# Squares of the keys kept in PSUM instead of in SBUF, in a fused attention and two-MLP kernel

## What was changed

The square is written over its PSUM bank as max(bank, 0) times the ReLU's copy in SBUF; rounding and low part read the bank. TensorE, and ScalarE's first copy of a step, now wait for the low parts instead of the ReLUs.

```diff
...
                 return [x[:, 2 * (g % 2) + f, :] for x in (SQH0, SQL0, SQ0)]
             return [x[:, 2 * g + f, :] for x in (SQH1, SQL1, SQ1)]
 
+        SQUARE_BANKS = (None, BANK_A, BANK_E, BANK_B, BANK_C)
+
         def gates_before(b, half):
             return HT * (2 * b + half)
 
...
                 if 0 < s <= STEPS:
                     pe.wait_ge(hid_low, 4 * s - 3)
                 elif q > 0:
-                    pe.wait_ge(relu_done, 4 * q - 3)
+                    pe.wait_ge(sq_low, 4 * q - 3)
                 product(s, BANK_A, A11, B11)
                 if 0 < s <= STEPS:
                     pe.wait_ge(hid_low, 4 * s)
                 elif q > 0:
-                    pe.wait_ge(relu_done, 4 * q)
+                    pe.wait_ge(sq_low, 4 * q)
 
             def hidden_second(s):
                 if s == 0:
...
             def gates(b, half):
                 pe.wait_ge(xr_low, KT * (2 * b + half + 1))
                 if half == 1:
-                    pe.wait_ge(relu_done, 4 * KG * (b + 1))
+                    pe.wait_ge(sq_low, 4 * KG * (b + 1))
                 elif b == 0:
                     pe.wait_ge(last_low, GATE_W + 1)
                     pe.wait_ge(acc_added, 2 * KT * STEPS)
...
             def keep_first(s):
                 if 0 < s <= STEPS:
                     act.wait_ge(hid_low, 4 * s)
+                elif s > STEPS:
+                    act.wait_ge(sq_low, 4 * (s - STEPS))
                 copy_on(s, P1, BANK_A, BANK_B)
                 if s == 0:
                     split_w2(0)
...
             def round_square(s, n):
                 q = s - STEPS
                 act.wait_ge(square_done, 4 * q + n)
-                high, _, plain = square_at(s, n)
-                act.activation(high, plain, ACT.Copy).then_inc(sq_high, 1)
-
-            def relu(s, n, sem_, count, at):
+                act.activation(square_at(s, n)[0], SQUARE_BANKS[n], ACT.Copy).then_inc(sq_high, 1)
+
+            def relu(s, n, sem_, count):
                 act.wait_ge(sem_, count)
-                act.activation(square_at(s, n)[2], at, ACT.Relu).then_inc(relu_done, 1)
+                act.activation(square_at(s, n)[2], SQUARE_BANKS[n], ACT.Relu).then_inc(relu_done, 1)
 
             def key_step(s):
                 keep_first(s)
                 keep_more(s)
                 if s + 1 < ALL:
                     split_w1(s + 1)
-                relu(s, 1, l1_done, product_done(s, P2), BANK_A)
-                relu(s, 2, combined, sum_done(s, C22), BANK_E)
+                relu(s, 1, l1_done, product_done(s, P2))
+                relu(s, 2, combined, sum_done(s, C22))
                 round_square(s, 1)
-                relu(s, 3, combined, sum_done(s, C21), BANK_B)
+                relu(s, 3, combined, sum_done(s, C21))
                 round_square(s, 2)
-                relu(s, 4, l1_done, product_done(s, P3), BANK_C)
+                relu(s, 4, l1_done, product_done(s, P3))
                 round_square(s, 3)
                 round_square(s, 4)
 
...
 
             def square(s, n):
                 dve.wait_ge(relu_done, 4 * (s - STEPS) + n)
-                plain = square_at(s, n)[2]
-                dve.tensor_tensor(plain, plain, plain, ALU.mult).then_inc(square_done, 1)
+                dve.scalar_tensor_tensor(out=SQUARE_BANKS[n], in0=SQUARE_BANKS[n], scalar=0.0, in1=square_at(s, n)[2],
+                                         op0=ALU.max, op1=ALU.mult).then_inc(square_done, 1)
 
             def low_square(s, n):
                 dve.wait_ge(sq_high, 4 * (s - STEPS) + n)
-                high, low, plain = square_at(s, n)
-                dve.tensor_tensor(low, plain, high.bitcast(F32), ALU.subtract).then_inc(sq_low, 1)
+                high, low, _ = square_at(s, n)
+                dve.tensor_tensor(low, SQUARE_BANKS[n], high.bitcast(F32), ALU.subtract).then_inc(sq_low, 1)
 
             def key_step(s):
                 dve.wait_ge(copied, copy_done(s, K7))
```

## The computation

```python
def _moe2_ref(x, mu_k, mu_r, w_k, w_v, w_r):      # x: 2 x 768 x 512, w_k: 512 x 1024, w_v: 1024 x 512
    x_prev = np.concatenate([np.zeros((B, 1, D)), x[:, :-1, :]], axis=1)
    xk = mu_k * x + (1.0 - mu_k) * x_prev
    xr = mu_r * x + (1.0 - mu_r) * x_prev
    k = np.maximum(xk @ w_k, 0.0)
    v = k * k @ w_v
    r = 1.0 / (1.0 + np.exp(-(xr @ w_r)))
    return (r * v).astype(np.float32)
```

## Baseline

| | before |
|---|---|
| median of 3 runs | 518.81 us |
| the profiled execution's own time | 522.11 us |
| span of its profile | 520.4 us |
| mean granted TensorE clock | 0.98 |
| PE busy | 496.0 us (95%) |
| PEld busy (weight loads) | 461.0 us (89%) |
| VectorE (DVE) busy | 299.3 us (58%) |
| ScalarE (ACT) busy | 264.1 us (51%) |
| GpSimd (POOL) busy | 331.6 us (64%) |

### Profiler output for the unedited kernel

The page is one execution under the profiler, slowest core; times in us unless marked ns, Lnnn a source line. Parts: engine busy times, 40 slices in busy tenths (PEclk is TensorE's granted clock), DMA queues, the critical chain, the costliest instruction groups (busy, mean ns, idle before and its releaser), DMA issues.

```text
span 520.4 us, 10022 instructions
## 1 busy us (share of the span) xinstructions
PE 496.0 (95%) x4020; PEld 461.0 (89%) x4020; DVE 299.3 (58%) x672; ACT 264.1 (51%) x569; POOL 331.6 (64%) x262
## 2 busy tenths in 40 slices
PE   7999999999999999999999999999788998979997
PEld 5877788999999999999999999999777878969885
DVE  6877772445544445546667644696678543685501
ACT  5878886535454233354346554544655533655310
POOL 4136898687777776555688999945377794455000
PEclk9799999999999999999999999999899998999999
DMA  7877870122122122122122143410011111010101
GB/s 268 284 220 226 271 237 6 42 81 83 42 81 82 40 83 80 43 83 81 42 81 80 43 132 105 167 42 25 17 40 42 61 40 36 25 42 1 42 20 60
DMA packets 21249, 45.21 MB, mean 87 GB/s; under 512 B 2256, under 2 KB 2640, under 8 KB 21200
## 3 DMA queue, kind: packets, MB, share of 16 engines
q1 hardware_dynamic: 20336, 42.71, 24.8%
q10 hardware_dynamic: 864, 1.84, 1.0%
HBM read 41.39 MB, written 3.15 MB: 86 GB/s over the span
## 4 chain that ended last, share of the span: by engine, by line
PE 84%; DVE 8%; ACT 2%; DMA 2%; issue 1%; POOL 1%; ACTq 0%; SPq 0%; DVEq 0%
PE psum L687 31%; PE psum L738 24%; PE psum L780 9%; PE psum L774 6%; DVE sq_plain L1289 5%; PE psum L533 3%; PE psum L571 3%; PE psum L547 2%; DVE sq_low L1294 2%; PE psum L563 2%; PE psum L579 1%; PE psum L586 1%; DMA v_in<-in_v 1%; DMA k_in<-in_k 1%; POOL w_low L1452 1%
## 5 line engine op out<-in xcount | busy, mean ns | idle before, releaser
L1452 POOL TENSOR_TENSOR w_low<-w_plain,w_high 128x1792 fp32r<-128x1792 f32 (+2 forms) x26 | 97.7, 3762 | 90.1 <-ACT w_high L937 90.0
L687 PE MATMUL psum<-x_high,w_high 128*128 128x384 f32 x336 | 116.3, 346 | 11.5 <-ACT psum L910 9.0
L687 PE MATMUL psum<-x_low,w_high 128*128 128x384 f32 x336 | 115.5, 344 | 0.0
L687 PE MATMUL psum<-x_high,w_low 128*128 128x384 f32 x336 | 115.0, 342 | 0.0
L1268 DVE TENSOR_TENSOR Y<-psum,Y 128x384 f32<-128x384 f32 x128 | 71.2, 557 | 52.3 <-PE psum L738 51.9
L1447 POOL TENSOR_TENSOR w_plain<-w_plain 128x256 f32<-128x256 f32 x96 | 80.0, 854 | 16.9 <-DMA w_plain<-in_moe_w_k 10.9
L738 PE MATMUL psum<-hid_high,w_high 128*128 128x384 f32 x256 | 85.6, 334 | 0.3 <-POOL w_low L1467 0.3
L738 PE MATMUL psum<-hid_low,w_high 128*128 128x384 f32 x256 | 85.5, 334 | 0.0
L738 PE MATMUL psum<-hid_high,w_low 128*128 128x384 f32 x256 | 85.5, 334 | 0.0
L687 PEld LDWEIGHTS psum<-x_high,w_high 128*128 128x128 f32 x336 | 65.2, 194 | 14.2 <-ACT psum L910 10.3
L910 ACT ACTIVATE psum<-psum 128x384 f32<-128x384 f32 x48 | 22.8, 474 | 102.8 <-PE psum L687 102.8
(11 more groups left out here) (125 smaller groups left out, 853.6 us busy)
## 6 DMA issues: line engine op xcount, KB each, us to landing
w_plain<-in_moe_w_ch SPq DMA_DIRECT2D x32, 256.0 KB, 3.0
w_plain<-in_moe_w_ch SPq DMA_DIRECT2D x16, 512.0 KB, 3.4
v_in<-in_v SPq DMA_DIRECT2D x16, 384.0 KB, 5.1
w_plain<-in_moe_w_k SPq DMA_DIRECT2D x16, 256.0 KB, 2.9
v_rest<-in_v_rest SPq DMA_DIRECT2D x8, 384.0 KB, 4.0
k_in<-in_k SPq DMA_DIRECT2D x6, 512.0 KB, 4.8
out<-result SPq DMA_DIRECT2D x12, 256.0 KB, 2.0
q_in<-in_q SPq DMA_DIRECT2D x6, 384.0 KB, 3.3
```

The source lines that it names most:

```text
L687: mm = pe.matmul(to, wt[:, w, i, :], xt[:, x, i, :], start=first and i == 0 and n == 0, stop=i == 1 and n == 2, skip_group_check=not first)
L1452: op = pool.tensor_tensor(W1L[s % 2][:, a:b, :, :], W1[s % 2][:, a:b, :, :], W1H[s % 2][:, a:b, :, :].bitcast(F32), ALU.subtract)
```

## Timing with the edit

Run time went down by 2.7%.

The changed kernel takes 504.88 us (median of four runs, 503.18 to 505.49) beside 519.4 us for the kernel before, run with it: a ratio of 0.9727, 95% interval 0.9686 to 0.9769. One of the four runs of before took 678.45 us, a slow one; the other three have a median of 518.81 us, by which the change saves 13.9 us. The profiled execution of the changed kernel took 503.18 us (span 501.4), that of before 522.11 us (span 520.4), so the pair of traces shows 19.0 us, more than the medians do.

The account below looks back on a forecast made before the run. TensorE was taken as the key stage's limit, idle only where squares hold it up: 9.0 + 1.6 = 10.6 us, less 1.5 us. So 518.8 - 9.1, about 509.7 us; predicted 510 us, range 506 to 515.

Parts of the forecast that it names:

- the squares shrink by about 0.8 us each, 25 us of VectorE time: VectorE's 32 squares: one PSUM operand escapes exclusion with GpSimd, so each falls from 1,340 ns by about 0.8 us.
- TensorE's idle time is what the end gains, 10.6 us less 1.5 us that stays: Key stage: TensorE's 9.0 us idle for ScalarE's bank A copy and 1.6 us before values go, less 1.5 us.
- The 1.5 us: Taken off the 10.6 us gain, since VectorE's shifts, still all in SBUF, may now meet GpSimd.
- the 2.5 us TensorE waits ahead of the second batch's keys stay: Wait for GpSimd's forms from VectorE's shifts: these start earlier by about as much as TensorE arrives earlier; nothing counted.
- the added waits for low parts are hidden: Between key steps: some 2.2 us from relu to low part hides behind 18 value products, 4.38 us, and one more product.
- the end gains only TensorE's idle: Whole kernel: of 25 us VectorE time saved, the end gains only TensorE's idle, 10.6 us, 9.1 us after the deduction.

Follow-up runs that it names:

- with the memset: The kernel before, with GpSimd's 4.07 us subtraction for the low part of w_k in the key steps replaced by a memset to zero: 505.18 us (0.968).

## Review

### Why the prediction was wrong

The main cause of the 14.5 us is that VectorE no longer gives GpSimd anything to hold up. GpSimd subtracts the low part of a weight block in 4.07 us, and in seven key steps of the kernel before that starts 0.5 to 2.0 us ahead of VectorE's first square. The square, with both sources in SBUF, then ends 0.4 us after GpSimd's subtraction, whenever it started: squares of 2.42 to 4.02 us, and 1,340 ns on average over all 32. Nine more squares took about 1.09 us each beside GpSimd's sums of the weights. Taking GpSimd's subtraction away, with VectorE's instructions untouched, gave 549 ns squares and 505.2 us beside 520.3 us (0.968), as much as the change itself gives (0.9727; the intervals overlap). Giving the changed square two SBUF sources again, its result still in PSUM, brought squares of 4.02 us and 515.3 us beside 520.3 us (0.9883).

The Trainium skill states this, in "SBUF — State Buffer", section "Who interferes with whom": a VectorE instruction with two SBUF inputs contends with a GpSimd instruction that reads SBUF, not with one that only writes it; and one with at most one SBUF input, outside the two-port performance modes, does not contend. The traces agree: 4.02 us with two inputs, 546 ns with one even where the result goes to SBUF, 0.55 us beside a memset.

Point by point:

- That the squares shrink by about 0.8 us each, 25 us of VectorE time: they did, from 1,340 to 556 ns. The low parts gained too, 766 to 551 ns. The low part counts for less than the square: with only the square reading PSUM the low parts took 1,111 ns, TensorE waited 5.2 us in the key stage instead of 3.0 us, and the kernel took 507.3 us beside 520.3 us (0.9722, no worse a ratio than the whole change has).
- That TensorE's idle time is what the end gains, 10.6 us less 1.5 us that stays: those waits went altogether, 10.6 us, and in their place stands only 0.4 us for a GpSimd result ahead of the gates. With the other wait of the stage, TensorE's idle time went from 13.1 to 3.0 us, 10.1 us less where 9.1 us were counted. The 1.5 us were taken off because VectorE's shifts might meet GpSimd: those shifts, still in SBUF, did rise from 1,040 to 1,155 ns for the `xr_plain` group, but no wait of TensorE came of it.
- That the 2.5 us TensorE waits ahead of the second batch's keys stay: right, 2.6 us.
- That the added waits for low parts are hidden: right in the changed kernel, where none shows. They are hidden only because squares and low parts are fast: with the square held up again, the one at a step's second product cost TensorE 5.5 us, over four steps.
- The step that failed is the sum "the end gains only TensorE's idle". It priced the products behind each wait the same before and after, and so came to 9.1 us where the medians show 13.9 to 14.5 us. In the profiled execution of before the granted clock was 0.65 to 0.67 for some 4.9 us behind each of three waits and 0.81 for 9.1 us behind a fourth, a mixture of the two levels 1.2 and 2.4 GHz, and 1.00 after the change: about 7 us, beside 10.1 us of idle time. Of these, 5.4 us lie behind three waits that the change removed. The other 1.6 us lie behind the wait ahead of the second batch, which stayed: the clock fell there in the traces with only the square in PSUM (2.5 us of wait) and with the memset (2.1 us) too, so that it did not fall in the changed kernel's trace is not shown to come of the change. Signs of the low clock were at hand before, as the mean of the first product group (346 ns, now 337 ns) and the two dips to 8 in the clock's row.

Whether idle time brings the clock down, or is merely near it, was tried from both sides, with one trace of each kernel. In the kernel before, the clock fell behind all four long waits; with unread products in the same four gaps it was 1.00 behind each, but it fell behind two other waits, of 4.3 and 1.8 us, that were left empty. Three stalls of 8.7 us in all, put into the changed kernel, took it to 516.5 us, with the clock down behind one of them and behind the wait ahead of the second batch, each time for 1.6 us; the same stalls with unread products in them took it to 514.1 us on the same chip, with the clock at 1.00 behind every wait. Every fall of the clock in the key stage, in all the traces, began within 2 us behind a wait of TensorE that was left empty, of 1.8 to 4.3 us. The Trainium skill, "TensorE: Matmul & The Clock Gate", Part 1, says that the idle state is the slow one and that activity releases the full clock; that agrees with these runs. But a wait does not always bring a fall: the kernel whose changed square read SBUF twice had 10.4 us of waits, up to 2.6 us long, and none. Why a wait of 3.2 us lowered the clock in one place and another of that length did not stays open.

It also stays open how much of the medians' 14.5 us is clock. The profiled pair shows 19.0 us; the run of before in it is 2.7 us slower than its median, that of after 1.7 us faster. Over all runs the mean granted clock lay at 0.977 to 0.987 before and at 0.989 to 0.993 after, so the clock is part of it in each run, by a varying amount. Among the 25 runs of the kernel before that stood beside the other kernels, those with a granted clock of 0.980 or less had a median 1.6 us longer than the rest on one chip and 2.3 us longer on the other. 14.5 less the 10.1 us of idle time leaves some 4 us, an estimate of the clock's part.

A correction that runs against the simple reading: in the kernel before, filling TensorE's four gaps with unread products kept the clock at 1.00 behind them and still did not help, 523.6 beside 520.3 us. The faster products delivered the next block earlier into the same 4 us subtraction, the squares rose from 1,340 to 1,493 ns, TensorE waited about 6 us more at other places, and behind two of these waits, of 4.3 and 1.8 us, the clock fell and took back some 3 of the 7 us. With the hold-up there, most of what the clock gave went into longer waits behind it.

### What to carry to other kernels

Where the duration of a VectorE operation varies widely for one shape (0.54 to 4.02 us here), look at what GpSimd runs at that moment; one source operand in PSUM, or a GpSimd operation that only writes, takes the hold-up away, and the next VectorE operation with two SBUF sources inherits it if it is left. When a long wait of TensorE is to go (2.4 to 3.2 us here), look at the granted clock and the duration of the products behind it as well, and add what they lose. And try each gain against what lies next on the path: products sped up ahead of a hold-up can wait longer in it.

### What the runs showed of the hardware that was not expected

- The granted clock is not a function of the length of a wait alone: 2.4 us of idle brought it down in the kernel before, 3.2 us once did and once did not with the stalls, and 2.6 us ahead of the second batch's keys did with the stalls and did not in the changed kernel. The shortest wait with a fall behind it was 1.8 us, in the kernel before with its gaps filled.
- A square from two SBUF sources (here the same tile) is held up just as long with its result in PSUM, 4.02 us.
- A GpSimd memset of 128x1792 took 1.60 us, where the subtraction of the same size takes 4.07 us, and left VectorE at 0.55 us.
